# Three single-pass products for w_out and the projections in a chain of attention and expert layers on one core

## The edit

The products with w_out and the 14 projections take the form that the products with w_in already have: both operands are split into a high and a low part in F32R, and three products are added. ScalarE makes the high part of a gated tile, GpSimd its low part; VectorE makes both for the eighth tile, in halves of 384 tokens, and makes the low part of the MLP's result. The low part of w_out is formed once by GpSimd, stored in DRAM, and loaded again for each batch in two halves. The projection weights are loaded and split in the first batch's MLP stage. Some of the next batch's work moves within the lists of VectorE and ScalarE; the order of two pieces of the transfer list moves too.

```diff
-CUM_AT = [0, 0, 0, 2, 4, 6, 8, 10, 10]
+CUM_AT = [0, 1, 2, 3, 5, 7, 9, 10, 10]
+FIRST_CUM_AT = [0, 0, 0, 2, 4, 6, 8, 10, 10]
...
-            sp.dma_start(wout[:], w_out).then_inc(s_w, 16)
-            for dst, src in ((wq, w_q), (wk, w_k), (wvg, w_vg), (wo, w_o)):
-                sp.dma_start(dst[:], src).then_inc(s_wc, 16)
+            sp.dma_start(raw_out.rearrange("p (m n) -> p m n", m=MT), w_out).then_inc(s_or, 16)
+            sp.dma_start(wo[:], w_o).then_inc(s_wc, 16)
...
             load_heads(0, 0)
+            sp.wait_ge(s_os2, 16)
             load_heads(0, 1)
...
                 store_out(b, 0)
                 if more:
+                    move_decay(b + 1, UNITS - 1, 0, NC - 1)
                     store_unit(b + 1, UNITS - 1)
-                    move_decay(b + 1, UNITS - 1, 0, NC - 1)
...
             def first_tap(b, mt):
                 act.wait_ge(s_hr, NN * (MT * b + mt) + NN)
+                if mt >= 2:
+                    act.wait_ge(s_hl, (MT - 1) * b + mt - 1)
...
+            def gated_high(b, mt):
+                act.wait_ge(s_hg, (MT - 1) * b + mt + 1)
+                nc.scalar.activation(hgate(mt, 0), cv[:, mt % 2, :], ACT.Copy).then_inc(s_hh, 1)
...
                     first_tap(b, mt)
+                    if mt >= 1:
+                        gated_high(b, mt - 1)
+                    if b == 0 and 3 <= mt < 6:
+                        weights_high(mt - 3)
...
+            out_weights_high()
             w_squares(0, 0)
...
+            act.wait_ge(s_ol, MT)
             copy_k(0, 0)
...
+            def last_gate(b):
+                mt = MT - 1
+                dve.wait_ge(s_sg, MT * b + mt + 1)
+                for n in range(NN):
+                    own = slice(n * NT, (n + 1) * NT)
+                    hb, cb = h[:, mt % 2, 1 + n * NT:1 + (n + 1) * NT], cv[:, mt % 2, own]
+                    TT(hgate(mt, 0)[:, own], hb, cb, ALU.mult).then_inc(s_lh, 1)
+                    TT(cb, hb, cb, ALU.mult).then_inc(s_lh, 1)
+                    dve.wait_ge(s_lh, 2 * NN * b + 2 * n + 2)
+                    TT(hgate(mt, 1)[:, own], cb, hgate(mt, 0)[:, own], ALU.subtract).then_inc(s_ll, 1)
...
+            def weights_low(n):
+                w, raw = split[n]
+                dve.wait_ge(s_wh, n + 1)
+                TT(w[:, 1], raw, w[:, 0], ALU.subtract).then_inc(s_wl, 1)
+
+            def mlp_low(b):
+                for u in range(KT * NN):
+                    n, k = u // KT, u % KT
+                    own = slice(n * NT, (n + 1) * NT)
+                    dve.wait_ge(s_be, KT * NN * b + u + 1)
+                    TT(xT_lo[:, k, own], mlp_bank[u][:, 0:NT], xT_hi[:, k, own], ALU.subtract).then_inc(s_bl, 1)
...
-                    if more and mt == 1:
+                    if b == 0 and mt == 1:
                         norm(b + 1, UNITS - 1)
                         write_w(b + 1, UNITS - 1)
-                gate_h(b, MT - 1)
+                    if b == 0 and 4 <= mt < 7:
+                        weights_low(mt - 4)
+                last_gate(b)
                 if more:
-                    cum(b + 1, 0, UNITS, HEAD, HEAD + 2)
+                    cum_products(b + 1, 0, UNITS, HEAD)
+                mlp_low(b)
+                if more:
+                    cum_combine(b + 1, 0, UNITS, HEAD)
+                    cum(b + 1, 0, UNITS, HEAD + 1, HEAD + 2)
...
+        @block.gpsimd
+        def _(pool):
+            for mt in range(MT):
...
+                pool.tensor_tensor(first_low[:, o:o + DM], raw_out[:, own], wout[:].rearrange("p m n -> p (m n)")[:, own],
+                                   ALU.subtract).then_inc(s_ol, 1)
+            pool.wait_ge(s_ol, MT)
+            pool.dma_start(low_dram, first_low).then_inc(s_os2, 16)
...
+            for b in range(B):
+                for part in range(2):
+                    load_low(b, part)
+                for mt in range(MT - 1):
+                    pool.wait_ge(s_hh, (MT - 1) * b + mt + 1)
+                    pool.tensor_tensor(hgate(mt, 1), cv[:, mt % 2, :], hgate(mt, 0), ALU.subtract).then_inc(s_hl, 1)
...
             def mlp_products(b, mt):
-                pe.wait_ge(s_hg, MT * b + mt + 1)
-                for u in range(KT * NN):
+                if mt < MT - 1:
+                    pe.wait_ge(s_hl, (MT - 1) * b + mt + 1)
+                if mt % (MT // 2) == 0:
+                    pe.wait_ge(s_lo[mt // (MT // 2)], 16 * b + 16)
+
+                def product(u, part):
                     n, k = u // KT, u % KT
-                    last = MM(mlp_bank[u][:, 0:NT], wout[:, mt, k * P:(k + 1) * P],
-                              hgate(mt)[:, n * NT:(n + 1) * NT], start=(mt == 0), stop=(mt == MT - 1))
-                    if mt == MT - 1:
-                        last.then_inc(s_b2, 1)
+                    w = low_tile(mt) if part == 1 else wout[:, mt, :]
+                    return MM(mlp_bank[u][:, 0:NT], w[:, k * P:(k + 1) * P],
+                              hgate(mt, part // 2)[:, n * NT:(n + 1) * NT],
+                              start=(mt == part == 0), stop=(mt == MT - 1 and part == 2))
+
+                if mt < MT - 1:
+                    for u in range(KT * NN):
+                        for part in range(3):
+                            product(u, part)
+                else:
+                    for n in range(NN):
+                        own = range(n * KT, (n + 1) * KT)
+                        pe.wait_ge(s_lh, 2 * NN * b + 2 * n + 1)
+                        for part in range(2):
+                            for u in own:
+                                product(u, part)
+                        pe.wait_ge(s_ll, NN * b + n + 1)
+                        for u in own:
+                            product(u, 2).then_inc(s_b2, 1)
...
                 if u == 0:
-                    pe.wait_ge(s_wc, 64)
-                    pe.wait_ge(s_be, KT * NN * b + KT)
+                    pe.wait_ge(s_wl, 3)
+                    pe.wait_ge(s_bl, KT * NN * b + KT)
...
+                w = {"v": wvg, "q": wq, "k": wk}[what]
+                for k in range(KT):
+                    for part, (x, r) in enumerate(((xT_hi, 0), (xT_hi, 1), (xT_lo, 0))):
```

More of the change, by code:

```diff
@@ L67 @@
 GAINS = NC - 1
-CUM_AT = [0, 0, 0, 2, 4, 6, 8, 10, 10]
-assert CUM_AT[-1] == HEAD
+CUM_AT = [0, 1, 2, 3, 5, 7, 9, 10, 10]
+FIRST_CUM_AT = [0, 0, 0, 2, 4, 6, 8, 10, 10]
+assert CUM_AT[-1] == FIRST_CUM_AT[-1] == HEAD
 HS = 64
@@ L83, with program @@
 PROBT = 4
+RING = 4
+HALF_OUT = MT // 2 * DM
 SCALE = 1.0 / float(np.sqrt(HD))
-def program(nc, a_in, qk_in, v_in, w_in, conv_w, w_out, w_q, w_k, w_vg, w_o, consts, out, g_dram, qk_dram):
+def program(nc, a_in, qk_in, v_in, w_in, conv_w, w_out, w_q, w_k, w_vg, w_o, consts, out, g_dram, qk_dram, low_dram):
     with ExitStack() as ctx:
@@ L106, in program @@
         wconv = sb("wconv", [P, MT, 3])
[L107 to L110, removed]
+        wout = sb("w_out_hi", [P, MT, DM], F32R)
+        wq = sb("wq_hi_lo", [P, 2, KT, E * HD], F32R)
+        wk = sb("wk_hi_lo", [P, 2, KT, E * HD], F32R)
+        wvg = sb("wvg_hi_lo", [P, 2, KT, E * HD + E], F32R)
         wo = sb("wo", [P, E // 2, DM])
@@ L121, in program @@
         st = sb("st", [2 * D, 2, H, HS])
+        with nc.sbuf_tensor("mlp_hi_lo", [P, 2 * RING * S], F32R) as mlp_parts:
+            xT_hi, xT_lo = (mlp_parts[:, r * KT * S:(r + 1) * KT * S].rearrange("p (k s) -> p k s", k=KT)
+                            for r in range(2))
+            first_low = mlp_parts[:, H * 2 * CH * SLOTS_A - MT * DM:]
         heads = sb("heads", [P, SLOTS_A * 2 * H * CH])
@@ L132, in program @@
         cv = sb("cv", [P, 2, S])
+        with nc.sbuf_tensor("w_out_lo", [P, 2 * E // 2 * S + NC * E * HD], F32R) as out_low:
+            wout_lo = out_low[:, out_low.shape[1] - MT * DM:]
         attn = sb("attn", [P, 2 * E // 2 * S + NC * E * HD])
@@ L171, in program, with hgate, low_tile @@
         mask_parts = attn[:, attn.shape[1] - 4 * P:]
+        split, o = [], 0
+        for w in (wq, wk, wvg):
+            n = KT * w.shape[3]
+            split.append((w, v[:].rearrange("p c h n -> p (c h n)")[:, o:o + n].rearrange("p (k n) -> p k n", k=KT)))
+            o += n
+        assert o <= NC * H * HS
         wide_weights = stage[:, 0:2 * E * HD]
-        xT = heads[:, 0:KT * S].rearrange("p (k s) -> p k s", k=KT)
         probT = xs[:, 2 * SHORT:2 * SHORT + PROBT * KEYS].rearrange("p (b s) -> p b s", b=PROBT)
         assert 2 * SHORT + PROBT * KEYS <= xs.shape[1]
-        def hgate(mt):
-            return heads[:, mt * S:(mt + 1) * S]
+        raw_out = xs[:, 0:MT * DM]
+        def hgate(mt, part):
+            o = (2 * (mt % RING) + part) * S
+            return mlp_parts[:, o:o + S]
+        def low_tile(mt):
+            o = (MT - 1 - mt) * DM
+            return wout_lo[:, o:o + DM]
         wide = [ctx.enter_context(nc.psum_tensor(f"wide{i}", [P, 1024], F32)) for i in (0, 1, 2)]
@@ L233, in program @@
         s_w = sem("weights_loaded")
-        s_wc = sem("weights_c_loaded")
```

(164 more changed lines are left out.)

1 line of the change is left out of this document (added).

## The computation

```python
# layer 1, per batch (4) and head (8), 768 tokens, 48 wide: a complex-gated linear recurrence
a = a / |a| * min(|a|, 0.999)
S_t = a_t * S_(t-1) + k_t v_t^T ;  x_t = q_t Re(S_t)          # x: 768 x 384
# layer 2: gated MLP with a convolution over tokens
h = relu(x @ w_in)                                            # 768 x 1024
x = (h * sigmoid(conv3(h))) @ w_out                           # 768 x 384
# layer 3: four attention experts, two of them chosen for each token
for e in range(4):
    q, k, v = x @ wq[e], x @ wk[e], x @ wv[e]                 # 64 wide
    y = softmax(causal(q k^T / 8)) @ v @ wo[e]
    out += chosen(x @ w_gate, e) * weight(e) * y
```

## Where the time went without the edit

| | |
|---|---|
| median of three runs | 788.14 us (787.99 to 788.83) |
| the profiled execution, its own time | 786.61 us |
| its span in the trace | 784.8 us |
| TensorE matmul busy | 679.6 us, 87% |
| VectorE busy | 549.5 us, 70% |
| ScalarE busy | 408.6 us, 52% |
| GpSimd busy | 0.2 us, 4 instructions |
| chain that ended last, by engine | PE 59%, DVE 27%, DMA 5%, ACT 4%, issue 3% |

### Profiler output for the unedited kernel

One profiled execution on the slowest core, in us unless ns is written; L12 is line 12 of the kernel. 1 busy time (PEld: TensorE's weight loads), 2 busy tenths in 40 slices (PEclk: granted clock), 3 DMA queues, 4 the chain that ended last, 5 costly groups with the idle time before them and its releaser, 6 DMA issues.

```text
span 784.8 us, 13046 instructions
## 1 busy us (share of the span) xinstructions
PE 679.6 (87%) x5208; PEld 508.0 (65%) x5208; DVE 549.5 (70%) x1091; ACT 408.6 (52%) x743; POOL 0.2 (0%) x4
## 2 busy tenths in 40 slices
PE   0026626899999999999999999999999999999998
PEld 0025525776756788876666788776566888766665
DVE  4999794899967568799787476998685465430431
ACT  7503055733757864534767774446576225343564
POOL 0000000000000000000000000000000000000000
PEclk9999667999999999999999999999999999999999
DMA  8494535410028844500059555100186240000001
GB/s 336 171 221 139 122 110 94 161 41 0 1 81 203 219 104 75 192 0 1 0 141 249 157 110 169 46 1 1 40 202 163 61 85 1 1 0 1 1 22 41
DMA packets 95837, 73.83 MB, mean 94 GB/s; under 512 B 10913, under 2 KB 87969, under 8 KB 95137
## 3 DMA queue, kind: packets, MB, share of 16 engines
q1 hardware_dynamic: 95776, 73.01, 34.2%
HBM read 49.34 MB, written 23.65 MB: 93 GB/s over the span
## 4 chain that ended last, share of the span: by engine, by line
PE 59%; DVE 27%; DMA 5%; ACT 4%; issue 3%; SPq 1%; DVEq 0%; ACTq 0%
PE wide L1426 7%; PE wide L1407 6%; PE wide L1303 5%; PE bank L1477 5%; PE wide L1378 5%; DVE cv L1038 5%; PE wide L1461 4%; PE wide L1368 4%; PE bank L1495 4%; DVE m L867 3%; PE wide L1315 3%; PE wide L1402 3%; DVE m L866 2%; DVE heads L1042 2%; PE bank L1378 2%
## 5 line engine op out<-in xcount | busy, mean ns | idle before, releaser
L1078 DVE TENSOR_REDUCE nmax<-wide 128x1 f32<-128x768 f32 (+2 forms) x96 | 55.3, 617 | 80.7 <-PE wide L1435 80.7
L1368 PE MATMUL wide<-x_hi_lo,win_hi 128*128 128x384 f32 x384 | 109.0, 354 | 1.9 <-DVE x_hi_lo L1000 1.9
L1378 PE MATMUL wide<-heads,wout 128*128 128x384 f32 x256 | 88.3, 488 | 1.8 <-DVE heads L1042 1.8
L1303 PE MATMUL wide<-heads 96*128 96x128 f32 x384 | 55.6, 305 | 24.1 <-DMA heads<-heads_dram 23.9
L1038 DVE SCALAR_TENSOR_TENSOR cv<-h,wconv,cv 128x768 f32<-128x768 f32 x64 | 64.8, 1013 | 14.9 <-ACT cv L611 13.1
L1368 PEld LDWEIGHTS wide<-x_hi_lo,win_hi 128*128 128x128 f32 x384 | 69.9, 188 | 6.5 <-issue 3.8
L606 ACT ACTIVATE h<-wide 128x384 f32<-128x384 f32 x64 | 31.4, 492 | 81.2 <-PE wide L1368 64.1
L1303 PEld LDWEIGHTS wide<-heads 96*128 96x128 f32 x384 | 51.5, 215 | 28.6 <-DMA heads<-heads_dram 24.7
L1378 PEld LDWEIGHTS wide<-heads,wout 128*128 128x128 f32 x256 | 47.7, 190 | 31.1 <-DVE heads L1042 5.1
L1426 PE MATMUL wide<-attn 64*128 64x512 f32 (+3 forms) x256 | 65.0, 482 | 2.3 <-ACT attn L634 2.3
L658 ACT ACTIVATE xs<-wide 128x896 f32<-128x896 f32 x48 | 44.1, 918 | 43.7 <-PE wide L1461 43.5
(11 more groups left out here) (141 smaller groups left out, 1340.3 us busy)
## 6 DMA issues: line engine op xcount, KB each, us to landing
heads<-heads_dram SPq DMA_DIRECT2D x96, 192.0 KB, 4.3
araw<-a_in SPq DMA_DIRECT2D x12, 768.0 KB, 6.1
araw<-qk_in SPq DMA_DIRECT2D x12, 768.0 KB, 6.5
heads_dram<-m SPq DMA_DIRECT2D x24, 384.0 KB, 4.2
heads_dram<-araw SPq DMA_DIRECT2D x24, 384.0 KB, 4.5
v<-v_in SPq DMA_DIRECT2D x4, 1536.0 KB, 6.6
out_dram<-h SPq DMA_DIRECT2D x24, 192.0 KB, 3.5
wout<-w_out_t SPq DMA_DIRECT2D x1, 1536.0 KB, 11.9
```

What stands on the lines that cost most here:

```text
L1078: dve.tensor_reduce(nmax[:, t, side:side + 1], slot_scores(t, side), AXX, ALU.max, negate=True).then_inc(s_nm, 1)
L1303: last = MM(low[2 + quad][:, hh * P:(hh + 1) * P], k_of(c, hd), q_of(c, hd), start=True, stop=True)
L1368: last = MM(low[u % 2][:, 0:NT], w[:, k, mt * P:(mt + 1) * P], xs[:, k, n * NT:(n + 1) * NT], start=(k == 0 and part == 0), stop=(k == KT ...
L1378: last = MM(mlp_bank[u][:, 0:NT], wout[:, mt, k * P:(k + 1) * P], hgate(mt)[:, n * NT:(n + 1) * NT], start=(mt == 0), stop=(mt == MT - 1))
```

## On the chip

New time over old: 1.0605, so slower.

The changed kernel takes 836.4 us (median of four runs, 834.37 to 842.46), against 788.07 us before on the same chip (median of four as well): a ratio of 1.0605, interval 1.057 to 1.064. It is 48 us slower. Its profiled execution took 836.36 us, with a span of 834.5 us.

A forecast was written before the change was run, and what follows sets the result against it. The prediction took TensorE to bound the MLP and projection stages, with VectorE close behind. Batch savings of 3 + 7 + 7 + 8 = 25 us, with 2 us taken off for new waits, gave 765 us, range 753 to 780.

The forecast's parts named there:

- TensorE's saving: MLP and projection stages: TensorE has some 9 us a batch less to do, 36 us in all, not all arriving.
- The step that failed: MLP stage, second and third batch: VectorE's chain loses about 3 us and falls below TensorE's 50 us; 7 us saved each.
- The 3 us of gate work: MLP stage, second and third batch: about 3 us of the next batch's gate work leaves VectorE's chain.
- The rival named as the slow way: MLP, three batches: held tap buffer or GpSimd disturbing VectorE lengthens tile period from 7 to about 8.5 us; near 800 us; slower 0.12.
- the sum: Four batches' savings, 3 + 7 + 7 + 8 = 25 us less, before 2 us taken off for new waits.
- The turns were put at 2 us: Experts' stage: 2 us taken off the saving for new waits, as its VectorE and transfer lists do not shrink.
- some 0.5 us: Before each projection stage: waits of some 0.5 us for the low parts, counted as within the batch savings.

## Looking back

### Why the prediction was wrong

The main cause of the 48 us: each of GpSimd's 28 subtractions of 768 columns stops VectorE for about 1.6 us (an instruction of 0.75 us takes 2.36 to 2.40), and in the first three batches VectorE's list is what sets the length of the MLP stage. With the kernel before left as it was, and only an unused subtraction of this size added after seven gates of each batch, the time rose from 788.8 to 823.2 us. With the change's own subtractions cut to 8 columns (that kernel leaves out the low parts of a batch's first seven tiles) the MLP stages gave back 37.0 of the 43.4 us that they had grown.

- **TensorE's saving was sized rightly.** A tile's products with w_out were to fall from 3.87 to 3.12 us; they take 3.16. The projections were to give 3 us a batch and gave 4.1, since the three narrower products of a v projection take 0.37 us and not the 0.44 of before. The projections are the only part that arrived: 16.4 us in all.
- **The step that failed** is that VectorE's chain, from the first product with w_in to the last gate, "comes out below TensorE's new 50 us" in the second and third batch. It took the old lengths of VectorE's instructions, less 3 us of work that leaves the stage. Seven stops of 1.6 us, 11 us a batch, are missing from it. The MLP stages of these two batches took 69.7 us where they had taken 57.3 and 57.4; I had forecast 7 us less for each batch together with its projections. The period of a tile rose from 7.12 to 8.73 us, one stop more.
- **The 3 us of gate work did not leave the stage either.** The instructions moved from the middle of the tiles to the stage's start, ahead of the last low part that TensorE's products with w_in need, and in the second batch TensorE now waits there for 2.8 us (341.64 to 344.46), where it waited 0.4 before.
- **The rival named as the slow way** spoke of a tile period of 8.5 us from the copy and the subtraction that hold the tap buffer, "or GpSimd disturbing VectorE", and of near 800 us. The period is close to the measured one, though no row gave it its size; of the two mechanisms the second is shown. With the low part signalled at once and a full subtraction done afterwards, awaited only by the projections, the first three MLP stages stayed at 72.6, 69.8 and 69.8 us. Waiting for the low part costs 6 us in the last batch (59.2 us against 53.1) and at most 2.2 us in the others. The rival's time fell short too, by 36 us, with the start and the turns below as part of it. Its chance, 12%, was too small for a kernel whose VectorE was busy 43.75 of 49 us in that stage.
- **The start was not in the sum.** The eight subtractions that form w_out's low part meet VectorE's chain in the same way at 30 to 43 us, and the first product with w_in comes at 148.4 us after 141.5. With them cut to 8 columns, together with the two other costs, it comes at 141.4.
- **The turns were put at 2 us and cost 15.7.** The transfer list moves the decay ahead of the last store, so the store and the load of gates behind it wait for a round trip of 6.6 us. In the first turn TensorE is idle for 8.9 us instead of 2.0, and busy for 84.6 us instead of 82.9, at a mean granted clock of 0.98 instead of 1.00. With the two lines put back the two turns that load gates took 6.1 and 3.2 us less, and the kernel 828.4 us. Some 3 us a turn remain even then; the later place of the products in VectorE's list is the candidate, and it was not tried alone.
- **Even without the stops TensorE's saving does not arrive in the first three batches.** With all three costs taken away together the kernel takes 783.4 us, 0.8% under before, and the first three MLP stages take 63.1, 60.2 and 58.7 us after 58.7, 57.3 and 57.4. In the first, VectorE's list sets the time: with the narrow subtractions alone, VectorE is busy 58.1 of its 63.1 us, where it was busy 53.7 of 58.7 before. The window of that run (stretch, length, busy us of PE, PEld, DVE, ACT, POOL, granted clock, share and GB/s of the transfers):

```profile
146.70:209.80 63.10, 55.43 (x293) 53.03 (x289) 58.10 (x97) 33.19 (x51) 6.15 (x8) 0.95 0.26 94
```

VectorE's own new work there, the weights' low parts, the eighth tile's gate in two parts and the low part of the MLP's result, makes a net 4.4 us, as much as the stage grew. In the second and third batch VectorE is busy only 1.4 us longer than before, and there TensorE's new waits take the saving. With all three costs away TensorE is idle for 7.1 of the third stage's 58.7 us (before, 0.8 of 57.4): 2.8 at the moved gate work, 2.1 before the first products with w_out, 1.9 before the first projection. The forecast had "some 0.5 us" for the last of these and nothing for the others.

The Trainium skill describes the mechanism: "SBUF — State Buffer", section "SBUF: two separate sides", says that GpSimd and VectorE share one pair of SBUF ports under an exclusive lock that is held for a whole instruction, and that a VectorE instruction with two SBUF inputs falls under it against a GpSimd instruction that reads SBUF. The traces agree: all the stretched instructions read two SBUF tiles, and those of the MLP loop end roughly their own length after GpSimd does (one of 0.75 us ended 0.62 us after it). The Trainium skill's "GPSIMD Engine Reference", section 3.1, gives 4497 ns for a float32 tensor_tensor of 2,048 elements; scaled to 768 that is an estimate of 1.69 us, and the shortest of the 28 in the MLP loop took 1.80.

### What to carry to other kernels

Work given to an idle GpSimd is not free while VectorE is near its limit and its instructions there read two SBUF tiles, as they did here: add nearly the whole of GpSimd's duration (1.6 us of stop for 1.8 us of work) to VectorE's chain, before asking whether the offloaded instruction would have been cheaper on VectorE itself. When two engines are close to co-limiting a stage (here 48.6 and 43.75 of 49 us), a saving on one is worth only the gap to the other, so re-add the other's list with the new work in it. And look at where moved work lands: 3 us taken out of the tiles came back as a wait of 2.8 us at the stage's start. In an in-order transfer list, look for a wait on a round trip (6.6 us here) ahead of the transfer that the next stage needs.

### What the runs showed of the hardware that was not expected

GpSimd waits for VectorE as well. Its subtraction takes 1.80 us at the least, when no VectorE instruction is running, and 2.34 when it begins 0.64 us before the end of one; in the kernel before with the unused subtraction added, each begins 0.85 us before such an end, and the median of the 28 was 2.52 us.

TensorE's clock fell to its lower level (1.2 GHz) for most of the stretch behind some short waits. In the fourth batch of the change TensorE was busy throughout 736 to 750.3 us at a granted clock of 1.00, and then idle until 752.17; the windows from 750 us on (stretch, length, busy us of PE, PEld, DVE, ACT, POOL, the granted clock, and share and GB/s of the transfers):

```profile
750.00:752.20 2.20, 0.32 (x3) 0.03 (x1) 2.10 (x2) 0.24 (x1) 1.80 (x1) 1.00 0.00 0
752.20:754.00 1.80, 1.80 (x6) 1.80 (x7) 0.89 (x2) 0.84 (x1) 0.00 (x0) 0.53 0.00 0
754.00:756.00 2.00, 2.00 (x9) 2.00 (x8) 1.97 (x5) 0.00 (x0) 0.00 (x0) 0.57 0.01 4
756.00:760.00 4.00, 4.00 (x25) 3.97 (x23) 2.03 (x5) 1.28 (x4) 0.00 (x0) 1.00 0.00 0
```

At 0.53 to 0.57 of full speed the twelve products from 752.17 took 3.91 us instead of 2.11. So a wait of 2 us cost nearly 2 us more behind it. It was not so behind every wait: after 1.62 us of it in the second batch (377.14 to 378.76) the granted clock stayed at 1.00. Over the span the granted clock was 0.947, after 0.976 before.
